# Linear-recurrence attention and two MLPs: one written-out step list, earlier phases, GpSimd scans in slots 1 and 2

**Trace summary.** The page is one execution under the profiler, slowest core; times in us unless marked ns, Lnnn a source line. Parts: engine busy times, 40 slices in busy tenths (PEclk is TensorE's granted clock), DMA queues, the critical chain, the costliest instruction groups (busy, mean ns, idle before and its releaser), DMA issues.

```text
span 1390.4 us, 30742 instructions
## 1 busy us (share of the span) xinstructions
PE 1254.2 (90%) x12128; PEld 793.7 (57%) x12128; DVE 836.4 (60%) x1221; ACT 547.8 (39%) x1136; POOL 544.8 (39%) x720
## 2 busy tenths in 40 slices
PE   0477689999999989999999989999999999999998
PEld 0366556665565556665565556665565556665555
DVE  7788767673958557673958547673858556341101
ACT  2534444545363344545353344534353343421100
POOL 3404082733646443733645443643645443000000
PEclk9996789999999999999999999999999999999999
DMA  3940101010010201010010201010010100000000
GB/s 84 238 139 19 42 12 41 13 36 27 2 43 3 64 8 40 14 36 26 2 43 3 59 13 40 15 36 26 2 43 3 49 13 1 10 2 18 0 0 17
DMA packets 55549, 44.59 MB, mean 32 GB/s; under 512 B 39904, under 2 KB 45280, under 8 KB 55392
## 3 DMA queue, kind: packets, MB, share of 16 engines
q1 hardware_dynamic: 51936, 37.76, 10.8%
q10 hardware_dynamic: 3456, 4.72, 0.9%
HBM read 37.75 MB, written 7.08 MB: 32 GB/s over the span
## 4 chain that ended last, share of the span: by engine, by line
PE 62%; POOL 14%; issue 10%; DVE 8%; ACT 3%; POOLq 1%; DMA 1%; DVEq 0%; SPq 0%; ACTq 0%
PE mo L493 17%; PE mo L479 16%; PE mo L486 14%; POOL chain_tmp L350 4%; POOL bp_tmp L374 3%; PE mo L500 3%; POOL un L351 3%; PE sc L571 2%; PE mo L508 2%; POOL bp L378 2%; PE sc L577 2%; POOL bp L377 2%; PE sc L600 1%; PE tr L590 1%; PE tr L537 1%
## 5 line engine op out<-in xcount | busy, mean ns | idle before, releaser
L493 PE MATMUL mo<-x2T,w_sb 128*128 128x384 f32 x864 | 298.2, 494 | 4.7 <-ACT x2T L675 4.7
L493 PEld LDWEIGHTS mo<-x2T,w_sb 128*128 128x128 f32 x864 | 157.8, 190 | 106.8 <-ACT x2T L675 7.1
L479 PE MATMUL mo<-xT,wv_sb 128*128 128x384 f32 x576 | 209.9, 501 | 0.0
L479 PE MATMUL mo<-xT,wg_sb 128*128 128x384 f32 x576 | 203.7, 490 | 0.0
L486 PE MATMUL mo<-h,wo_sb 128*128 128x384 f32 x576 | 198.5, 490 | 0.0
L479 PEld LDWEIGHTS mo<-xT,wg_sb 128*128 128x128 f32 x576 | 108.2, 192 | 69.9 <-issue 1.8
L486 PEld LDWEIGHTS mo<-h,wo_sb 128*128 128x128 f32 x576 | 105.0, 190 | 63.5 <-issue 1.4
L903 DVE TENSOR_TENSOR QT<-QT,MB 96x768 f32<-96x768 f32 x96 | 113.6, 1183 | 43.4 <-PE sc L571 25.2
L479 PEld LDWEIGHTS mo<-xT,wv_sb 128*128 128x128 f32 x576 | 103.4, 191 | 57.3 <-issue 1.2
L893 DVE TENSOR_TENSOR KT<-KT,MB 96x768 f32<-96x768 f32 x96 | 130.5, 1360 | 4.6 <-DVE h L862 4.5
L775 ACT COPY MK<-KT 96x768 f32<-96x768 f32 x80 | 73.7, 921 | 134.2 <-DVE KT L893 131.6
(11 more groups left out here) (133 smaller groups left out, 1844.4 us busy)
## 6 DMA issues: line engine op xcount, KB each, us to landing
kn<-in_k_dram SPq DMA_DIRECT2D x16, 288.0 KB, 4.5
qn<-in_q_dram SPq DMA_DIRECT2D x16, 288.0 KB, 4.5
out_dram<-x2T ACTq DMA_DIRECT2D x24, 192.0 KB, 1.9
un<-in_a_re_dram SPq DMA_DIRECT2D x15, 288.0 KB, 3.2
un<-in_a_im_dram SPq DMA_DIRECT2D x15, 288.0 KB, 3.3
w_sb<-in_moe_w_dram SPq DMA_DIRECT2D x3, 1152.0 KB, 15.9
v_turned<-in_v_dram SPq DMA_DIRECT2D x8, 288.0 KB
wo_sb<-in_moe_w_out_dram SPq DMA_DIRECT2D x1, 2304.0 KB, 21.2
```

Of the source, the lines that this page charges most:

```text
L479: last = nc.tensor.matmul(mo[bank][:, 0:TOK], w[:, c, g * P:(g + 1) * P], xT[:, c, :], start=c == 0, stop=c == KM - 1)
L493: last = nc.tensor.matmul(mo[bank][:, 0:TOK], w3_sb[i][:, c, g * P:(g + 1) * P], x2T[:, c, :], start=c == 0, stop=c == KM - 1)
```

**Timings so far.**

- time, median of 3 (range): 1391.12 us (1391.02 to 1392.93)
- the profiled execution, its time and its span: 1392.18 us, 1390.4 us
- busy share PE, DVE, ACT, POOL: 90%, 60%, 39%, 39%
- PE busy in 0 to 175 us: 88.5 us
- PE waits before 180 us, the longest sums: 23.0 for DVE (L516), 12.9 and 12.9 for ACT (L537), 10.2 for DVE (L525), 6.3 for DVE (L537)
- the same run of twelve gate and value matmuls in consecutive tiles: 226.84, 381.64, 541.03, 695.80, 854.85, 1009.66 us
- mean of one `scan` product on POOL, one `chain` product: 1182 ns, 674 ns
- engine instructions by queue: q8: 101 packets of 1.65 MB; q14: 56 of 0.46 MB

**Computes.**

```python
# attention with a complex decay per step; B=4, H=8, S=768, D=48
mag = sqrt(a_re**2 + a_im**2); a = a * min(mag, 0.999) / (mag + 1e-6)
for t in range(S):
    S_re, S_im = ar*S_re - ai*S_im + k[t] (x) v[t], ar*S_im + ai*S_re
    y[t] = q[t] @ S_re
x = y as (3072, 384)
x = (silu(x @ w_gate) * (x @ w_val)) @ w_out              # d_ff 1536
out = max(x @ w1, x @ w2, x @ w3) @ w_out2                # d_ff 768
```

**Change tried.** The three kinds of order (early slots, loop body, tail) become one list `order()`, sorted over all slots and tiles, and every engine's program is written out in full, with no loop. Slots 1 to 15 take `normalise` and `scan` on POOL, so slots 1 and 2 move from DVE; slot 3's turns move from POOL to DVE. Slot 1 has its own `tmp`, chain scratch and semaphores, its `a0`, `a1` and `d0` stand in the prologue, and the rest of its phases stand behind the first transposes of slot 0. Slot 2's `a0`, `d0`, `a1` stand inside slot 0 and the rest at the head of slot 1. From slot 3 on the phases are placed after the turns of the slot before instead of at the slot's end. The masks are built by ACT instead of POOL. In slots 0 and 1 ACT's two table preloads are left out.

```diff
-AHEAD = ("a0", "d0", "d1", "a1", "d2", "d3", "unit", "a2", "d4", "d5")
+TOTAL = B * SLOTS
+LAST_ROTATED_BY_DVE = 3
+def early_attention(start):
+    steps = [(0.5 + 1.2 * i, ("T", i)) for i in range(TURNS)]
+    steps += [(4.0, "M"), (4.1, "W"), (6.9, ("B", 0)), *score_steps(9.5, 3.4, 5.1, 3.4)]
+    steps += [(37.2, ("K", 0)), (37.3, ("K", 1)), (37.4, ("K", 2)), (38.5, "U"), (39.5, ("Y", 0)), (39.6, ("Y", 1))]
+    steps += [(5.2, "d6"), (14.5, "bp")]
+    steps += [(36.0, "pre"), (37.3, "c0"), (37.31, "c1"), (37.32, "c2"), (38.6, "rk"), (38.7, "rq")]
+    return [(start + at, a) for at, a in steps]
+def phases(first):
+    steps = ((0.0, "a0"), (0.6, "d0"), (0.65, "d1"), (1.0, "a1"), (2.1, "d2"), (2.2, "d3"), (2.3, "unit"), (3.1, "a2"),
+             (3.5, "d4"), (4.3, "d5"))
+    return [(first + at, a) for at, a in steps]
+def factors(local, on_dve):
+    steps = [(local, "bp"), (local + 8.8, "pre"), (local + 9.2, "c0"), (local + 10.8, "c1"), (local + 12.4, "c2")]
+    return steps + ([(local + 12.45, "rk"), (local + 12.5, "rq")] if on_dve else [])
+def order(lag=0.0):
+    for p in range(EARLY):
+        put(p, early_attention(-40.0 * (EARLY - p)))
+        put(p, [(-40.0 * (EARLY - p) + at, a) for at, a in
+                ((0.1, "d1"), (0.2, "d2"), (0.3, "d3"), (0.4, "unit"), (2.5, "a2"), (2.6, "d4"), (2.7, "d5"))])
+    put(1, [(-60.0, "a0"), (-47.0, "d0"), (-46.9, "a1")])
+    start, turned = 0.0, 0.0
+    for p in range(EARLY, TOTAL):
+        shift = max(0.0, turned - start)
+        put(p, [(start + shift + at, a) for at, a in attention()])
+        length = sum(parts(f) for f in MOE_FILLS[p % QUADS])
+        if p + 1 < TOTAL:
+            first = max(turned + (4.2 if p == EARLY else 2.0), start - sum(parts(f) for f in MOE_FILLS[(p + 1) % QUADS]) + 22.0)
+            put(p, phases(first))
+            local = max(first + 10.6, start + shift + 4.6)
+            put(p, [(max(first + 5.1, start + shift + 6.2), "d6"), *factors(local, p + 1 <= LAST_ROTATED_BY_DVE)])
+            turned = local + (14.0 if p + 1 <= LAST_ROTATED_BY_DVE else 16.2)
+        start += length
...
 # PE; ACT and DVE alike
-            for p in range(EARLY):
-                for place, a in early_slot(p):
-                    step(0, place, a)
-            pe.wait_ge(ld_w, 16 * (2 * 4 * HQ + 5))
-            with pe.Fori(0, B - 1) as b:
-                for p in range(EARLY, EARLY + SLOTS):
-                    slot(b, p, MOE_FILLS[p % QUADS])
-            for p in range(EARLY, SLOTS):
-                slot(B - 1, p, MOE_FILLS[p % QUADS])
+            for kind, p, a in order():
+                if kind == "att":
+                    step(0, p, a)
+                    continue
+                if not loaded:
+                    pe.wait_ge(ld_w, 16 * (2 * 4 * HQ + 5))
+                    loaded = True
+                moe_fill(0, p, *a)
 # ACT
-                    nc.scalar.preload_act_table_set("natural_log_exp_and_others")
+                    if p >= EARLY:
+                        nc.scalar.preload_act_table_set("natural_log_exp_and_others")
-            for a in ("a0", "a1", "a2", "bp", "pre"):
-                step(0, -1, a)
+            for place, a in ((-1, "a0"), (-1, "a1"), (0, "a0"), (-1, "a2")):
+                step(0, place, a)
             act.wait_ge(consts, 1)
+            build_masks()
+            for place, a in ((-1, "bp"), (-1, "pre"), (0, "a1")):
+                step(0, place, a)
 # POOL
+            for p in range(1, TOTAL):
+                local_products(p)
+                scans(p)
+                if p > LAST_ROTATED_BY_DVE:
+                    turns(p)
```

More of the change, by code:

```diff
@@ L80, with score_steps @@
 LAG = 1.15
-N_DVE, N_DVE_PHASE, N_TURN, N_CHAIN = (12, 11), 10, 38, 23
+N_DVE = (12, 11)
 N_LEVELS, N_MK = 7, 6
-AHEAD = ("a0", "d0", "d1", "a1", "d2", "d3", "unit", "a2", "d4", "d5")
+TOTAL = B * SLOTS
+MOE_FILLS = [list(range(0, 25)), list(range(25, FILLS))]
+LAST_ROTATED_BY_DVE = 3
 def parts(f):
     return K1 // KM if F_O1 <= f < F_W else K2 // KM if f >= F_O2 else 1
-def score_steps(start, every, head):
-    at = [start + every * i for i in range(STEPS)] + [start + every * (STEPS - 1) + 1.0]
+def score_steps(start, every, head, scale=1.0):
+    at = [start + every * i for i in range(STEPS)] + [start + every * (STEPS - 1) + scale]
@@ L102, in score_steps @@
     steps = [(at[i], ("S", i)) for i in range(STEPS)]
     steps += [(at[0] - head, ("L", 0))]
[L104 to L108, removed]
-    return steps
[L112 to L124, removed]
-    start = 0.0
[L126 to L131, removed]
-    return [x for _, x in sorted(steps, key=lambda x: x[0])]
@@ L135, in early_slot @@
[L135 to L150, removed]
+    steps += [(at[i - 1] + (0.35 if i > 6 else -0.4) * scale, ("L", i)) for i in range(2, STEPS + 1)]
@@ new lines, in score_steps @@
+    steps += [(at[i - 1] + 0.3 * scale, ("Q", i)) for i in range(1, STEPS + 1)]
+    steps += [(at[i] + 0.9 * scale, ("D", i)) for i in range(STEPS)]
+    steps += [(at[i] - 0.05 * scale, ("B", i)) for i in range(1, 7)]
+    steps += [(at[5] + scale, "X")]
+    return steps
+def early_attention(start):
[5 more added lines that the diff above has]
+    return [(start + at, a) for at, a in steps]
@@ new lines, in factors, with put @@
+def factors(local, on_dve):
+    steps = [(local, "bp"), (local + 8.8, "pre"), (local + 9.2, "c0"), (local + 10.8, "c1"), (local + 12.4, "c2")]
+    return steps + ([(local + 12.45, "rk"), (local + 12.5, "rq")] if on_dve else [])
+def order(lag=0.0):
+    steps = []
+    def put(p, items):
+        steps.extend((at, ("att", p, a)) for at, a in items)
+    for p in range(EARLY):
[15 more added lines that the diff above has]
+        start += length
+    start = 0.0
+    for p in range(EARLY, TOTAL + QUADS):
+        for f in MOE_FILLS[p % QUADS]:
+            for i in range(parts(f)):
+                late = min(lag, 0.3) if F_O2 - 2 <= f < F_O2 or f == F_W - 1 else lag
+                steps.append((start + 0.5 + (late if i == parts(f) - 1 else 0), ("moe", p // QUADS - 1, (f, i))))
+                start += 1.0
+    return [x for _, x in sorted(steps, key=lambda x: x[0])]
@@ L265, in wait, with phase_value, on_dve_value, tmp_of @@
                 eng.wait_ge(s, value)
-        def ended(b, p, i):
-            return isinstance(b, int) and b == B - 1 and (p, i) > (SLOTS - 1, TR_PRE)
+        turn_order = [(p, {"bp": TR_BP, "pre": TR_PRE}.get(a) if isinstance(a, str) else
+                       {"T": 0, "K": TR_K, "Y": TR_Y}[a[0]] + a[1])
+                      for kind, p, a in order() if kind == "att" and (a in ("bp", "pre") or a[0] in ("T", "K", "Y"))]
+        turn_at = {(-1, TR_BP): 0, (-1, TR_PRE): 1, **{x: i + 2 for i, x in enumerate(turn_order)}}
         def tr_at(p, i):
-            return (p * TR_SLOT + i) % 2 if p >= 0 else i - TR_BP
+            return turn_at[p, i] % 2
         def tr_value(b, p, i):
-            if p < 0:
-                return 1
-            return b * (SLOTS * TR_SLOT // 2) + ((p * TR_SLOT + i + 2 - 2 * ended(b, p, i)) // 2 + 1)
+            return turn_at[p, i] // 2 + 1
+        def phase_value(b, p, n, i):
+            return i if p <= 1 else (p - 1) * n + i
+        def on_dve_value(b, p):
+            return 1 if p == 0 else p + 1
+        def tmp_of(b, p):
+            return tmp_early if second(b, p) else tmp
         def sc_value(b, p, i):
@@ L294, in last_y @@
         def last_y(eng, b, p):
-            if isinstance(b, int) and b == 0 and p == 0:
+            if p == 0:
                 return
@@ L343, in level_step, with chain @@
             return h.bit_length()
-        def chain(eng, link, planes, j):
-            t, n = chain_tmp[:].rearrange("x (c e) d -> x c e d", c=2), J * D
+        def chain(eng, link, planes, j, products):
+            t, n = products.rearrange("x (c e) d -> x c e d", c=2), J * D
             before = free(planes, 2 * n + (j - 1) * D, [[0, 2], [-n, 2], [1, D]])
@@ L382, in scan, with unit_phase @@
                 last.then_inc(bp_ready, 1)
+        def unit_phase(eng, link, b, p, a):
+            un, t, own = un_of(b, p), tmp_of(b, p), second(b, p)
+            if a == "d0":
+                eng.wait_ge(squares[own], phase_value(b, p, 2, 2))
+                link(eng.tensor_tensor(t[:, 0], t[:, 0], t[:, 1], ALU.add))
+                eng.scalar_tensor_tensor(out=t[:, 1], in0=t[:, 0], scalar=TINY, in1=t[:, 0], op0=ALU.is_lt,
+                                         op1=ALU.max).then_inc(n2_ready[own], 1)
+            elif a == "d1":
+                link(eng.scalar_tensor_tensor(out=un[:, 0], in0=t[:, 0], scalar=TINY, in1=un[:, 0], op0=ALU.is_lt,
+                                              op1=ALU.add))
+            elif a == "d2":
+                eng.wait_ge(seed[own], phase_value(b, p, 1, 1))
+                link(eng.scalar_tensor_tensor(out=t[:, 3], in0=t[:, 3], scalar=-0.5 * LN_SCALE, in1=t[:, 1],
```

(160 more changed lines are left out.)

131 lines of the change are left out of this document (30 added, 101 removed).

**Forecast.** PE was taken to bound the kernel from 170 us on, with mostly waiting before, paced by DVE. 1391 minus 12.5 (slot 2 entry), 11 (loop ends) and about 1.5 (early slots) gave 1366 us, range 1356 to 1379.

**Effect.** Change in run time: +2.2%.

The changed kernel took 1422.03 us (median of four, 1417.36 to 1424.60) against 1391.27 us for the kernel before: ratio 1.0215, 95% interval 1.0182 to 1.0248. It is slower by 31 us; a gain of 25 us was forecast.

What follows compares the result with a forecast made beforehand.

Steps and rivals of the forecast that it cites:

- The PE-bound stretch stays within 2 us of before: From 170 us on, loop ends aside: time within 2 us of before; slot 3's scan wait goes, its turns go to DVE.
- a rival at 5 in 100: Late code fetch and load waits behind the turns, 2 to 3 us in 12 slots: 30 us lost, about 1397 us; slower 0.05.
- Slots 0 and 1 gain about 1.5 us: Early slots: slot 0 gains one or two us, slot 1's period becomes about 57 to 58 us instead of 58.8.
- the entry to slot 2 gains 12.5 us: No wait for slot 3's load and phases before draining; first MLP matmul at about 157.5 instead of 170.10 us.
- The scans on POOL are no gain, since they stand behind the chain: Slots 0 and 1: scans follow the chain on POOL, normalise and scans taking 19.6 us, so earlier scores run into them.
- Writing out the loops gives 11 us: Three loop ends: a tile across one takes 4.4 us longer than one within; written out, some 11 us come back.

**Why the prediction was wrong.**

The main cause of the slowdown is where the written-out list puts the phases (decay normalisation on ACT and DVE) of slots 3 and later, with the steps that hang on them: the `bp` transpose, `pre` and `c0` to `c2`. They are tied to the end of the turns of the slot before, plus a margin. The phases of slots 3 to 8 so fall among the transposes and first score levels of the slot ahead, or run into them; those of later slots stand ahead of them but later than in the kernel before, from slot 12 on by one to two units of MLP work. With these steps put back where the kernel before has them, and all else of the change kept, the ratio fell from 1.0215 to 1.0021, which is 27 of the 31 us. Since that edit also puts slot 3's load wait back (slot 2's state step comes at 246.0 instead of 236.7 us), what the placing costs further on is more: from slot 2's state step to that of slot 14 the changed kernel needs 963.7 us, the kernel before with only its loops written out 928.8, a difference of 35 us. With the steps put back the changed kernel needs 931.9, so 32 of these us are the placing's, and 30 of them fall between slots 2 and 8. The phases were never moved without the `bp` transpose and what follows it, so the share of each in slots 2 to 8 is not shown.

In the traces the account closes: slots 0 and 1 give nothing (slot 2's state step comes 0.7 us later than before), written-out loops give 10.3 us from there to slot 14, the placing costs 32 and the rest of the change 3, which makes the measured 25 us between the two spans. The median times are 6 us further apart; the executions of the changed kernel that took longer had a lower granted clock.

Point by point:

- *The PE-bound stretch stays within 2 us of before.* This is the step that failed: against the kernel with only its loops written out this stretch lost 35 us, 32 of them by the placing. The forecast set slot 3's wait on POOL (5.1 us) against the turns that move to DVE, and put the new place of the phases at nothing. That ACT has some 7 us and DVE 9 us of phase work a slot, that PE's fixed order puts score levels between MLP groups, and that phases in front of those levels therefore stop PE, was not worked out. The nearest to it was a rival at 5 in 100: late instructions, and phases close behind the turns that make ACT and DVE wait for loads while PE's banks are full. Its price of 30 us was about right, but it took 24 us of gains as sure, where only the loops' share came, and so ended at 1397 us. Its cause was half right: in slot 3 there was no wait for a load, ACT and DVE were busy or waiting on each other, and PE stood 4.0 and 2.8 us before levels; and the code without loops was not slow. The formula for the places was in the diff; working it out for the phases of slots 3 to 8 would have shown that they begin 4, 2, 0 and 0 units behind the first transpose and then 3 and 2 ahead of it, where the kernel before has them 6 and 10 ahead from slot 4 on.
- *Slots 0 and 1 gain about 1.5 us and the entry to slot 2 gains 12.5 us.* This failed too. The state steps of slots 0 and 1 came at 99.9 and 160.5 us instead of 92.8 and 151.3, so these slots lost 9 us, and that took up what the entry gained. The first MLP matmul came at 170.14 us, before it was 170.10. The mechanism was there: ACT and DVE no longer waited for slot 3's load first, and between slot 1's turns and the first MLP matmul only 2 us went by instead of 11. But the turns ended at 168.2 instead of 158.8 us. The forecast took the place of the `bp` transposes on PE as free; PE stood there 8.3 us in slot 0, with a score level behind. It also took no load wait inside slot 0, and ACT waited 8.35 us there. Moving the `bp` transposes behind a later level, and slot 2's first phases to the end of slot 0, brought the first MLP matmul to 164.0 us.
- *The scans on POOL are no gain, since they stand behind the chain.* Right, though the forecast took 19.6 us for them: normalise and scans took 16.5 us on POOL (68.31 to 84.84 us), where DVE needs 7.6 us for them in the prologue of the kernel before (26.10 to 33.67 us). Even with those two moves `c0` came at 90.05 and 149.64 us, against 90.41 and 148.91 before. The Trainium skill (Trainium Architecture — The Big Picture, The five engines, in one table) has streaming elementwise work on GpSimd 2 times slower than on VectorE; this case's traces agree, with 2.2.
- *Writing out the loops gives 11 us.* Right in the sum: with that alone the kernel took 1381.32 us, ratio 0.9922. The way there was not quite the one forecast, 4.4 us at each of three ends: by the state steps, the tiles across the first two ends fell from 159.4 and 159.0 us to 155.9 and 154.1, the tile across the last one only from 156.3 to 155.7, and two tiles within a round gained 0.7 us each.

What stays open: with the phases exactly at their old places, the two moves in slots 0 and 1 in and the loops gone, the kernel is at 1389.84 us, some 8 us above the one with only its loops written out. At slot 1's state step it is already 5.3 us behind (157.0 against 151.7 us), at slot 2's 7.5 us (243.6 against 236.1 us). What share the scans on POOL have in that, and whether slot 3's turns on DVE or the masks on ACT cost anything, was not tried apart.

**What to carry to other kernels.**

When in-order engines share one step list, a time in the list is only a sort key: what counts is which steps of the other engines stand behind each step, on every engine. Work the list out slot by slot before timing it, above all where a start depends on the slot before, since a late start carries over many slots. A later place is not worse by itself: here a block 8.4 units ahead of the next slot stood in front of the last drains of the MLP, and PE waited 2.4 to 2.9 us; 0.8 units later most of it stood behind them, and PE waited 0.7 us. And change one thing at a time: here 10 us from the loops were hidden under 32 us from the places; and with all else of the places as before, the margin of two units alone cost 27 us.

**What the runs showed of the hardware.**

A short stop of PE can cost more than its length. In the changed kernel with its phases put back near their old places, but one to two units late, PE stood 2.44 us at the end of slot 11 and then ran 36 matmuls of 128x384 in 13.54 us; in the kernel with only its loops written out it stood 1.43 us and ran them in 11.85. The stretches of the two kernels (length, then busy time of PE, PEld, DVE, ACT, POOL, then PEclk, DMA share, GB/s), first the one with the phases late:

```profile
972.00:986.00 14.00, 13.62 (x39) 7.95 (x40) 4.67 (x7) 1.29 (x4) 9.74 (x19) 0.88 0.08 29
```

```profile
938.00:951.00 13.00, 12.18 (x41) 7.39 (x42) 2.26 (x4) 1.25 (x3) 10.89 (x21) 1.00 0.12 37
```

The granted clock of the whole stretch is 0.88, so part of it ran at 1.2 instead of 2.4 GHz; that is 1.7 us on top of the 1.0 us longer wait. The Trainium skill (TensorE: Matmul & The Clock Gate, What's actually happening) has the clock at 1.2 GHz when the engine is idle or cold; these two rows agree.

But the length of the stop does not settle it. Before the `bp` transposes early in slot 11 and before the last 36 matmuls at its end the changed kernel stands 1.70 and 2.44 us, and its clock stays at 1.00; with the phases put back one to two units late the stops at these spots are 1.71 and 2.44 us, and the clock falls at both. The windows around or right behind the two stops, the changed kernel first:

```profile
913.00:923.00 10.00, 8.35 (x165) 5.11 (x166) 8.08 (x11) 1.78 (x3) 8.35 (x9) 1.00 0.01 2
971.00:984.00 13.00, 12.35 (x41) 7.53 (x42) 4.94 (x7) 1.98 (x4) 8.71 (x16) 1.00 0.09 32
```

```profile
914.00:921.00 7.00, 7.00 (x105) 4.09 (x93) 6.44 (x9) 0.91 (x1) 6.49 (x7) 0.76 0.01 2
972.00:986.00 14.00, 13.62 (x39) 7.95 (x40) 4.67 (x7) 1.29 (x4) 9.74 (x19) 0.88 0.08 29
```

With nearly the same waits the stretch between the state steps of slots 10 and 12 took 156.5 us in the one and 160.3 us in the other. Before the last 36 matmuls of a tile, the twelve stops of 1.4 to 1.8 us in the traces of this case were all followed by 11.9 us; of 24 stops of 2.2 to 2.9 us, 21 were followed by 13.3 to 14.9 us and three by 11.85. What decides it was not tried.

The jump back at the end of a loop round was dear: ACT showed a pause of 3.62 us, and the tiles across the first two round ends took 4.2 to 4.6 us more than those within a round. Once the loops were written out the pause was 0.58 us and tiles there took 154.1 and 155.9 us. The tile across the third end, where the loop is left, became only 0.6 us shorter.
